# Attention with a two-layer tail: inputs laid out for the loads, queries and keys not turned, a first band of 32-query blocks

### What does this kernel compute?

```python
# q, k, v: (4 batches, 8 heads, 576 tokens, 64); float32
q_d, k_d, v_d = (t.reshape(B, H, 144, 4, 64).mean(axis=3) for t in (q, k, v))
out_up = np.repeat(sm_attn(q_d, k_d, v_d), 4, axis=2)      # coarse: softmax over 144 groups
mask = np.abs(pos[:, None] - pos[None, :]) < 4              # band: 7 keys for a query
out_local = softmax(where(mask, q @ k.T / 8, -1e9)) @ v
x = (out_up + out_local).transpose(0, 2, 1, 3).reshape(2304, 512)
h = x @ w_in;  r = maximum(h, 0);  x = (s * r * r + b) @ w_out      # 512 -> 2048 -> 512
h = x @ moe2_w_in;  out = (h - tanh(h)) @ moe2_w_out
```

### What does the change do?

The host lays out every input in the order in which it is loaded: each load is a plain block of rows. Queries and keys of the attention's coarse part arrive with the head dimension on the partitions, so they are not transposed: for batch 0 VectorE sums groups of 4 neighbours in place (`key_groups`, `query_groups`), for batches 1 to 3 GpSimd adds the four quarters of a stage (16 stages a batch, all on GpSimd; VectorE summed 7 of the 28 stages of batches 0 and 1). The band of batch 0 has 9 blocks of 32 queries and 38 keys for each half, four heads stacked on the 128 partitions, two rounds in place of four; before, it had 5 blocks of 60 queries and 66 keys and two heads. Its keys and queries are those of the coarse part, with no loads of their own. The coarse scores of batch 0 go in thirds of the queries: two thirds ahead of the first tile, one in it; its values are not summed in groups, but weighed by four products that accumulate. The weights of the first layer come in pieces of 1, 1, 2, 4, 4, 4 (first matrix) and 2, 2, 4, 4, 4 slices.

```diff
-    for half in range(2):
-        o.add("SP", 1.6, (0, 0, half, 6), ("load_dense_keys", half), kbytes=330)
-    o.add("ACT", 2.5, (0, 0), ("load_first_queries",), kbytes=330)
-    o.add("SP", 1.6, (0, 0, 1, 6, 1), ("load_last_queries",), kbytes=330)
-    o.add("SP", 3.0, (1, 0, 0), ("load_dense_values",), kbytes=870)
...
+    for hp in range(NPAIR):
+        o.add("SP", 0.5, (0, 0, hp), ("load_k0", hp), kbytes=298)
+        o.add("ACT", 0.5, (0, hp), ("load_q0", hp), kbytes=197)
+    for half in range(2):
+        o.add("SP", 0.5, (0, 1, half), ("load_values0", half), kbytes=590)
+    o.add("SP", 1.0, (0, 1, 2), ("load_band0",), kbytes=700)
+    o.add("SP", 0.5, (2, 3), ("load_q1",), kbytes=393)
+    o.add("SP", 1.0, (2, 4), ("load_band1",), kbytes=700)
...
+            if kind == "key_groups":
+                hp, = key
+                ve.wait_ge(s_k0[hp], 16)
+                ve.tensor_reduce(plain[:, hp, :], kT0[:, hp, HALO:HALO + SEQ].rearrange("p (g t) -> p g t", t=GROUP), AX_X, ALU.add
+                                 ).then_inc(s_kg, 1)
...
+            if kind == "dense_scores":
...
+                for c in range(BLOCKS):
+                    for hh in range(4):
+                        hp, rows = 2 * a + hh // 2, slice(hh % 2 * HD, (hh % 2 + 1) * HD)
+                        one = pe.matmul(acc[hh * QB:(hh + 1) * QB, a, c * BK:(c + 1) * BK], qT0[rows, hp, c * QB:(c + 1) * QB],
+                                        kT0[rows, hp, c * QB:c * QB + BK], start=True, stop=True)
+                one.then_inc(s_dsc, 1)
...
-            if kind == "transposes":
-                b, n = key
-                src, g0 = (qs, ks)[n // 3], (n % 3) * 3
...
-                for g in range(3):
-                    one = pe.transpose(pa[0:HD, r, g * P:(g + 1) * P], src[:, g0 + g, :], ident[:, :])
...
                 for kh in range(2):
-                    for h2 in range(2):
-                        one = pe.matmul(pa[h2 * HD:(h2 + 1) * HD, r, 0:cols.stop - cols.start],
-                                        vd[0:HG, kh, 2 * hp + h2, :], pT[0:HG, h2, kh, cols],
-                                        start=kh == 0, stop=kh == 1)
+                    for t in range(1 if b else GROUP):
+                        for h2 in range(2):
+                            w = vd[0:HG, kh, 2 * hp + h2, :] if b else val0[0:HG, hp // 2, kh, t, hp % 2 * 2 + h2, :]
+                            x = pT[0:HG, kh, :, h2, :] if b else pT0[0:HG, i % 2, kh, 0:n, h2, :]
+                            one = pe.matmul(pa[h2 * HD:(h2 + 1) * HD, r, 0:n * TQ], w, x, start=kh == 0 and t == 0,
+                                            stop=kh == 1 and (b > 0 or t == GROUP - 1))
...
+                half, quarter = stage.shape[1] // 2, stage.shape[1] // 4
+                g.tensor_tensor(out=stage[:, 0:half], in0=stage[:, 0:half], in1=stage[:, half:2 * half], op=ALU.add
+                                ).then_inc(s_pairs, 1)
...
+    across = lambda t: t.reshape(-1, NPAIR, 2, SEQ, HD).transpose(0, 1, 2, 4, 3).reshape(-1, NPAIR, P, SEQ)
+    ends = lambda t: _np.pad(t, ((0, 0), (0, 0), (HALO, HALO), (0, 0)))
+    qT, kT, vp = across(q), across(k), ends(v)
+    laid = {}
+    laid["k0"] = _np.pad(kT[0], ((0, 0), (0, 0), (HALO, HALO)))
+    laid["q0"], laid["q1"] = qT[0][:, :, :NOW_Q], qT[0][:, :, NOW_Q:]
```

More of the change, by code:

```diff
@@ L66 @@
 KEPT = 3
[L69 to L73, removed]
+QB = 32
+BK = QB + 2 * HALO
+BLOCKS = NS // QB
+BW = 2 * QB
+PAIRED = (BLOCKS + 1) // 2
+FOURS = HEADS // 4
+PADDED = SEQ + 2 * HALO
+NOW = 2
+NOW_Q = NOW * TQ * GROUP
+EVEN = [PAIRED, BLOCKS // 2]
 MASKED = -1.0e9
@@ L78, with first_piece @@
 SPARE = 0.75
[L79 to L87, removed]
+SEEN = {"load_k0": 1.5, "load_q0": 1.5, "load_values0": 1.5, "load_band0": 1.5, "load_stage": 1.5, "load_w1a": 2.0,
+        "load_w1b": 2.0, "load_band1": 2.0, "load_q1": 2.0}
+LOADS_A = [(0, 1), (1, 2), (2, 4), (4, 8), (8, 12), (12, 16)]
+LOADS_B = [(0, 2), (2, 4), (4, 8), (8, 12), (12, 16)]
+LPARTS = [(0, BLOCKS // 2), (BLOCKS // 2, 1)]
 SB = NSUB
-assert BSTEP1 * (BLOCKS - 1) + BQ == NS and DKEY % 3 == 0 and BSTEP1 * (BLOCKS - 1) - LKEY0[-1] == HALO
-def vector_sums(b, n):
-    return (b == 0 and n in DVE_KEYS) or (b == 1 and n < 6)
+assert BLOCKS * QB == NS and BK <= BW and FOURS == 2
+def first_piece(loads, f):
+    return next(i for i, (f0, f1) in enumerate(loads) if f0 <= f < f1)
 def low_maker(f, half):
@@ L132, in low2_maker, with pair_of, thirds_of, all_steps @@
     return "POOL" if x in POOL_LOWS else "DVE"
-def score_of(b, i):
-    return i % NPAIR, i // NPAIR
 def steps(b):
-    return 2 * NPAIR if b == 0 else NPAIR
-def folded(b, i):
-    return False
+    return NPAIR if b else 2 * NPAIR
+def pair_of(b, i):
+    return i % NPAIR
+def thirds_of(b, i):
+    return range(THIRDS) if b else range(NOW) if i < NPAIR else range(NOW, THIRDS)
 def step_count(b, i):
     return sum(steps(one) for one in range(b)) + i + 1
+def all_steps():
+    return [(b, i) for b in range(BATCH) for i in range(steps(b))]
 def parts_count(b, i):
-    return sum(steps(one) * (THIRDS if one else 2) for one in range(b)) + (i + 1) * (THIRDS if b else 2)
+    return sum(len(thirds_of(*one)) for one in all_steps()[:step_count(b, i)])
 def turned_in(b):
@@ L165, in kept_before, with last_use, sums_made, sums_count @@
 def kept_before(b, i):
[L167 to L170, removed]
+    n = step_count(b, i) - 1 - KEPT
+    return all_steps()[n] if n >= 0 else None
+def last_use(b, hp):
+    return (b, NPAIR + hp) if b == 0 else (b, hp)
+def sums_made(n):
+    return 2 if n < 2 * NPAIR and n % 2 else 1
+def sums_count(b, n):
+    return (b - 1) * sum(sums_made(one) for one in range(NLOAD)) + sum(sums_made(one) for one in range(n + 1))
 def turns(tiles, lag):
@@ L278, in plan @@
     lead = lambda b, late=False: 3 if b > 1 else 1.0 if b or late else 0.0
[L281 to L285, removed]
+    for half, loads in enumerate((LOADS_A, LOADS_B)):
+        for i, (f0, f1) in enumerate(loads):
+            after = [("weigh", 0, 2 * NPAIR - 1)] if half and f0 >= 2 * WGROUP else [("dense_values", FOURS - 1)] if half and f0 >= WGROUP else []
+            o.add("SP", 0.5, (2, f0 + 3 * half), (("load_w1a", "load_w1b")[half], i), after, kbytes=256 * (f1 - f0))
     for f, half in sorted(itertools.product(range(FT), range(2)), key=lambda one: turn_of(*one)):
         turn = turn_of(f, half)
-        after = [(("load_w1a", "load_w1b")[half], f // WGROUP)]
+        after = [(("load_w1a", "load_w1b")[half], first_piece((LOADS_A, LOADS_B)[half], f))]
         if half and f >= WGROUP:
-            after.append(("dense_values", NPAIR - 1))
+            after.append(("dense_values", FOURS - 1))
         if turn > HIGHS:
@@ L328, in plan @@
-    late = 1.0
[L329 to L341, removed]
@@ new lines, in plan @@
+        o.add("SP", 0.5, (0, 1, half), ("load_values0", half), kbytes=590)
+    o.add("SP", 1.0, (0, 1, 2), ("load_band0",), kbytes=700)
+    o.add("SP", 0.5, (2, 3), ("load_q1",), kbytes=393)
+    o.add("SP", 1.0, (2, 4), ("load_band1",), kbytes=700)
+    o.add("POOL", 5.0, (0, 1), ("dense_mask",))
+    for hp in range(NPAIR):
+        o.add("DVE", 0.8, (0, 0, hp), ("key_groups", hp), [("load_k0", hp)])
+        o.add("DVE", 1.15, (0, 0, hp), ("query_groups", hp, 0), [("load_q0", hp)])
+    for hp in range(NPAIR):
+        o.add("DVE", 0.8, (0, 0, 20), ("query_groups", hp, 1), [("load_q1",), ("hidden1", 0, 0)])
@@ new lines, in plan @@
+    for a in range(FOURS):
+        o.add("PE", 1.4, (0, 0, 3), ("dense_scores", a), [x for hp in (2 * a, 2 * a + 1) for x in (("load_k0", hp), ("load_q0", hp))])
+        o.add("DVE", 1.85, (0, 0, 9), ("dense_max", a), [("dense_scores", a), ("dense_mask",)])
+        o.add("ACT", 0.5, (1, 0, 4), ("dense_exp", a), [("dense_max", a)])
+        o.add("DVE", 1.2, (0, 0, 10), ("dense_norm", a), [("dense_exp", a)])
+        o.add("PE", 0.7, (0, 0, 5), ("dense_probs", a), [("dense_norm", a)] + ([("dense_place", a - 1)] if a else []))
+        o.add("ACT", 0.85, (1, 0, 5), ("dense_place", a), [("dense_probs", a)])
+        o.add("PE", 1.3, (0, 0, 6), ("dense_values", a), [("dense_place", a), ("load_band0",)])
@@ new lines, in plan @@
+    for hp in range(NPAIR):
+        o.add("DVE", 0.7, (0, 0, 0), ("dense_add", hp), [("dense_values", hp // 2), ("place_up", 0, hp)])
+    late = 1.0
+    for a in range(FOURS):
+        o.add("PE", 1.4, (0, 0, 21), ("late_scores", a), [("load_q1",), ("hidden1", 0, 0), ("dense_norm", FOURS - 1)]
+              + ([("late_norm", a - 1)] if a else []), late, fills=True)
+        o.add("DVE", 1.9, (0, 0, 21), ("late_max", a), [("late_scores", a), ("dense_probs", a)], 0.3, empties=("late_scores", a))
@@ L346, in plan @@
                   late, fills=True)
             o.add("ACT", 0.1 + 0.13 * n, (-1, 0, 22), ("late_place", a, part), [("late_probs", a, part)]
[L348 to L351, removed]
```

(176 more changed lines are left out.)

746 lines of the change are left out of this document (271 added, 475 removed).

### What does the profiler show before the change?

How to read it: one execution, slowest core, us unless ns; L and a number is a source line. 1 busy time by engine, 2 the same in 40 slices (tenths; PEclk the granted TensorE clock), 3 DMA queues, 4 the chain that set the end, 5 groups by cost and what they waited for, 6 DMA issues and landing times.

```text
span 886.3 us, 15933 instructions
## 1 busy us (share of the span) xinstructions
PE 875.3 (99%) x5961; PEld 823.0 (93%) x5961; DVE 592.6 (67%) x795; ACT 467.9 (53%) x1144; POOL 370.0 (42%) x352
## 2 busy tenths in 40 slices
PE   9999999999999999999999999999999999999997
PEld 8889899999999999999999999989899898998996
DVE  5749599989999999983203477677744448444444
ACT  5898594566546755435656454445433336333332
POOL 7767465976498663524732100013221416112120
PEclk9999999999999999999999999999999999999999
DMA  8981653243443222202102150100601011310012
GB/s 212 269 266 34 171 143 80 87 126 88 99 116 96 57 49 69 72 1 99 36 28 97 48 182 24 49 24 25 190 24 48 24 27 45 96 48 24 24 49 72
DMA packets 57904, 73.57 MB, mean 83 GB/s; under 512 B 19110, under 2 KB 36068, under 8 KB 57828
## 3 DMA queue, kind: packets, MB, share of 16 engines
q1 hardware_dynamic: 56233, 72.12, 29.3%
q10 hardware_dynamic: 1595, 0.43, 0.2%
HBM read 63.10 MB, written 9.44 MB: 82 GB/s over the span
## 4 chain that ended last, share of the span: by engine, by line
PE 93%; ACT 3%; DVE 3%; issue 1%; POOL 0%; ACTq 0%; POOLq 0%; DVEq 0%
PE acc L2263 23%; PE hid L2235 22%; PE hid L2300 19%; PE acc L2317 14%; PE pa L2317 7%; PE acc L2020 1%; PE pa L2193 1%; PE pa L2154 1%; PE pa L2029 1%; PE pa L2177 1%; DVE x2l L1638 1%; PE pa L2206 1%; ACT pc L1829 1%; DVE sum L1683 0%; PE hid L2243 0%
## 5 line engine op out<-in xcount | busy, mean ns | idle before, releaser
L1263 POOL TENSOR_TENSOR gl<-relu,gh 128x288 fp32r<-128x288 f32 x128 | 128.5, 1007 | 169.5 <-PE acc L2263 121.1
L2263 PE MATMUL acc<-gh,wbh 128*128 128x288 f32 (+1 forms) x512 | 154.3, 301 | 0.0
L2235 PE MATMUL hid<-xh,wah 128*128 128x288 f32 x512 | 153.6, 301 | 0.2 <-ACT relu L1916 0.2
L2263 PE MATMUL acc<-gl,wbh 128*128 128x288 f32 (+1 forms) x512 | 151.5, 296 | 0.0
L2263 PE MATMUL acc<-gh,wbl 128*128 128x288 f32 (+1 forms) x512 | 151.2, 295 | 0.0
L2235 PE MATMUL hid<-xh,wal 128*128 128x288 f32 x512 | 150.4, 295 | 0.0
L2235 PE MATMUL hid<-xl,wah 128*128 128x288 f32 x484 | 142.0, 294 | 0.0
L1916 ACT ACTIVATE relu<-hid 128x288 f32<-128x288 f32 x128 | 52.4, 409 | 126.4 <-PE hid L2235 102.2
L2300 PE MATMUL hid<-x2h,wqh 128*128 128x384 f32 x336 | 113.2, 337 | 2.4 <-DVE odd L1674 2.4
L2300 PE MATMUL hid<-x2h,wql 128*128 128x384 f32 x336 | 113.2, 337 | 0.0
L2300 PE MATMUL hid<-x2l,wqh 128*128 128x384 f32 x336 | 112.8, 336 | 0.0
(11 more groups left out here) (211 smaller groups left out, 1867.8 us busy)
## 6 DMA issues: line engine op xcount, KB each, us to landing
w2b_raw<-in_moe_w_out_dram SPq DMA_DIRECT2D x24, 512.0 KB, 3.5
kl<-in_k_dram SPq DMA_DIRECT2D x23, 240.0 KB
vl<-in_v_dram SPq DMA_DIRECT2D x23, 240.0 KB
x2T<-ystage SPq DMA_DIRECT2D x8, 576.0 KB, 3.2
own<-in_q_dram SPq DMA_DIRECT2D x11, 384.0 KB
wa_raw<-in_moe_w_in_dram SPq DMA_DIRECT2D x4, 1024.0 KB, 9.3
wb_raw<-in_moe_w_out_dram SPq DMA_DIRECT2D x4, 1024.0 KB, 13.5
x2raw<-x2T SPq DMA_DIRECT2D x10, 384.0 KB, 3.9
```

The source lines that it names most:

```text
L1263: g.tensor_tensor(out=gl[:, turn % LRING1, 0:NS], in0=relu[:, f % 2, :], in1=gh[:, turn % GRING1, 0:NS].bitcast(F32), op=ALU.subtract).the ...
L2235: one = pe.matmul(dst, w[:, group, d, cols], x[:, j % XRING, d, :], start=i == 0, stop=i == 3 * KT - 1)
L2263: one = pe.matmul(acc[:, d, n], w[:, f, cols], g[:, turn % ring, n], start=(f == 0 and p == 0), stop=(f == FT - 1 and p == 2))
```

### How fast was the old version?

| | us |
|---|---|
| time, median of 3 | 888.3 (888.06 to 888.61) |
| span of the profiled execution | 886.3 |
| busy: PE / weight loads / DVE / ACT / POOL | 875.3 / 823.0 / 592.6 / 467.9 / 370.0 |
| transposes of the identity that fill time (L2020), x131 | 20.6 |

### What did the forecast say?

The prediction took TensorE to bound nearly everything behind the opening, where it only waits. From 888.3 us it took 10 for the opening and 4 for the stream, giving 874 us, range 867 to 882.

### Did it help?

New time over old: 1.0241, so slower.

The kernel became slower: 909.8 us (908.4 to 910.9, 4 runs) against 888.2, a ratio of 1.0241 with a 95% interval of 1.0226 to 1.0255.

What follows compares the result with a forecast made beforehand.

Steps and rivals of the forecast that it cites:

- 24 us of loads become 17: Opening: loads shrink to 3.9 MB of straight rows, at 233 GB/s 24 us before and 17 after.
- The first product at about 29 us: End of the opening: a sum of DVE's work put the feed-forward part's first product there, from 39.1 us; 10 us gained.
- 4 us less in the stream: TensorE behind the opening: fewer transposes and turns, against more band and coarse value products; net -4 us.
- a starved GpSimd: Part of the slower case: starved DVE or POOL delays the first tiles; no size of its own.
- The rival in the forecast: Slower case: first product held by DVE at 39 us, costlier band products, delayed first tiles; about 891 us, slower given 0.03.
- the small band products: Part of the slower case: late band products on TensorE cost a full 36 ns a record, +4.6 us; the forecast took +2.

### Why was the prediction wrong?

The forecast was 874 us from 888.3: 10 us from an earlier first product and 4 from fewer TensorE instructions. Measured were 909.8. Two causes are shown. The larger is GpSimd's load behind the first product, where it now sums all token groups of batches 1 to 3: in the change with band loads of 48 rows, cutting each first addition of a group sum down to 16 columns (the short sums) let the time fall from 904.2 to 891.8 us, and TensorE's idle time from 100 to 260 us from 8.1 to 0.6 us. The other is the row count of the new band loads, which bring the values of batch 0's band: with 48 rows in place of 38 the change took 904.2 us in place of 909.8.

- **"24 us of loads become 17": the step that failed first.** The forecast divided bytes by the rate of the kernel before, 233 GB/s. That rate does not hold for loads of another shape. While the loads of 38 long rows were under way, the DMA engines moved 50 to 57 GB/s with 0.14 of their time busy, or 2.2 of 16 engines, and weights issued behind them took 26.3 us to land. With 48 rows the first weights landed 8.9 us sooner, and no such stretch is left: from 24 to 31 us the full DMA time is busy (a share of 1.10, at 256 GB/s). The Trainium skill, DMA: Bandwidth & Descriptors, section "Why a DMA increments its semaphore by 16 and not by 1", states that a load runs on the largest number of engines up to 16 that divides its slowest dimension; for 38 that is 2 and for 48 it is 16. The traces agree: 2.2 engines with 38 rows, and all of them with 48.
- **"The first product at about 29 us."** It came at 53.3, and at 46.1 with 48 rows. The sum had VectorE's work in it and left out two things. ScalarE's program has the copy of the first weights ahead of the attention's steps, so their landing (31.0 us, 22.1 with 48 rows) is in the chain. And, in the kernel with 48 rows, TensorE stopped for 5.5 us in the midst of 36 equal products with the DMA engines full, and worked behind it at the granted clock of 0.50 (1.2 GHz). With the later weights held back until those products were done, this stop was gone and the first product started at 40.6 us, but the time fell by only 0.9 us: the first tile then waited for weights. So an early first product is worth little while the weights are not there. That the time of the opening can be had at all was not shown by any run.
- **"4 us less in the stream": right for TensorE's own work, and hidden.** From the first to the last product of the first layer TensorE was busy 453.3 us for 456.2 before, 2.9 less. But it was idle for 13.4 us in place of 1.2, so that span grew from 457.4 to 466.7 us. With 48 rows and the short sums it was 455.7 us, with 3.5 us idle between 80 and 100 us still in it.
- **GpSimd was not in the sum: the step that cost most.** The forecast put new gaps of TensorE behind the opening at nothing, and named a starved GpSimd only in its rival, with no price of its own. In total GpSimd's group sums did not grow (106.3 us before, 104.6 after), but the 18.6 us of them that lay ahead of the old first product are gone, and behind the first product they grew from 87.7 to 104.6 us: VectorE no longer does the six stages of queries and keys of batch 1, and the sums go as 108 instructions where there were 72. The keys and queries of batch 3 are summed by 230 us where it was 270. So GpSimd's busy time between 100 and 260 us rose from 109.6 to 132.1 of 160. It also makes the low part of every activation, which TensorE needs in each of the 128 steps; in the change TensorE waited for it 6.4 us in all, and 2.9 us for the coarse queries that GpSimd sums.
- **Another order of the same work did not help.** The planner reckons the sums at 67.8 us and they take 104.6. With the right costs it put the steps in another order, and the time moved by 1.4 us. Moving eight stages to VectorE (with 48 rows) made it 8.7 us slower.

The rival in the forecast, 891 us, had the right side, but was 19 us short: it put the first product where it was before and named the small band products, and of the two causes above it had only the starved GpSimd, without a size.

Open: the 12.3 us are what the short sums give back, and these leave out 34.3 us of GpSimd's sums, where the change put 16.9 more behind the first product. Giving GpSimd the six stages more in the old kernel cost only 2.8 us. How much of the 12.3 is the added work, and how much that the same work falls in a shorter stretch, no run tells apart. About 3.5 us above the kernel before remain with 48 rows and the short sums, and 3.2 with the later weights held back too. In the change and in all its variants but one TensorE also waits 2.3 to 2.6 us near 100 us for VectorE, which has a band product of 2.49 us ahead of what TensorE needs, and the granted clock is 0.50 for some microseconds behind it; the kernel before waits 0.2 us there. No run tried another order.

### What carries over to other kernels?

Look at the number of rows of every load, not at its bytes alone: with ten rows of zeros more in a load, the loads behind it landed sooner. When a change takes work from the busiest engine, add up what it leaves on the engine that feeds each of its steps, by stretch and not in total: here GpSimd's total stayed the same. With GpSimd busy 72% of the stretch from 100 to 260 us TensorE lost nothing (the short sums), with 83 to 87% it lost 5 to 7% (the change with 48 and with 38 rows). And an earlier start counts only as far as the data of the next stage is there.

### What did the runs show of the hardware?

- TensorE stops in the midst of equal products, with nothing in the profile to wait for: 1.6 us in the change, 5.5 with 48 rows, 5.3 with sums on VectorE too, each time after the same 25 of 72 matmul records, with the DMA engines at 1.02 of their time in the kernel with 48 rows. With the later weights held back these engines were empty there and this stop was gone, but a stop of 2.9 us stood at 15.5 us, where they were full (1.05). Full DMA engines alone do not make it: the kernel before has no such stop, with a share of 0.96 to 1.04 from 20 to 60 us. In the kernel with the weights held back the only packet from 30 to 36 us is one of the instruction queue:

```profile
DMA packets 1, 0.02 MB, mean 3 GB/s; under 512 B 0, under 2 KB 0, under 8 KB 0
...
q8 instruction: 1, 0.02, 1.0%
```

That TensorE stops for its next block of instructions is an inference from these: no row ties the packet to the engine, and in the kernel with 48 rows the packet is over by 35 us and TensorE goes on at 37. The Trainium skill, Runtime: NRT & Kernel Launch, section "Instruction fetch mechanics", says that an engine's sequencer fetches its instructions through a DMA queue of its own, in blocks of 16 KiB or 256 instructions, and that the cost is mostly hidden. The packet's size agrees. If the stop is such a fetch, the hiding did not hold here, with full DMA engines and some 110 matmuls and weight loads a microsecond.
- In the change TensorE stood still from 20.5 us; the granted clock was 1.00 up to 23 us, 0.50 (1.2 GHz) from 24 to 36 and 1.00 again from 38. A second stop, of only 1.6 us at 42.6, was followed by 0.50 from 44 to 54 us, while TensorE was busy from 44.2 on. There the 47 records left of the 72 took 1.71 us, where all 72 take 1.31 at full clock, and the coarse value products behind them 2.76 us for 1.54. So a short stop can cost more in clock than in idle time.
